# Filler products, an earlier q load and moved parameter steps in the first units of a fused attention and MoE kernel

## What was changed

The load of q goes out ahead of the loads of the two taus and of the embedding, which now follow it and still stand ahead of the load of q's tails. `busy(n)` puts n products of the identity with itself into a bank that is written anew later: 8 before the product that spreads the taus, 8 between the first three groups of turns and the first scores. `scale_emb` stands behind the split of pair 0 and ahead of the first maximum, instead of between the second maximum and the first mask. `place_params` stands behind the masks of unit 2 instead of ahead of them.

```diff
--- before.py
+++ after.py
@@ -63,6 +63,7 @@
 COVER = (GT * P + EXPERTS * (P - 1) + P - 1) // P
 LAST = 3
 WARM = 26
+FILL = 8
 GN = GT * P
 BIG = 1.0e30
 Q_LOADS, V_LOADS, SPREADS = 16 * 3, 16 * 4, 16 * 8
@@ -457,9 +458,12 @@
 
         @block.sync
         def _(sp):
-            for i, t in enumerate((tau, moe_tau)):
-                sp.dma_start(taus[0:1, i:i + 1], t.rearrange("(a n) -> a n", a=1)).then_inc(taus_in, 16)
-            load_q(sp, 0, 0, (const_ready, 1), lambda: sp.dma_start(emb_row[:, :], emb).then_inc(params_in, 16))
+            def first_params():
+                for i, t in enumerate((tau, moe_tau)):
+                    sp.dma_start(taus[0:1, i:i + 1], t.rearrange("(a n) -> a n", a=1)).then_inc(taus_in, 16)
+                sp.dma_start(emb_row[:, :], emb).then_inc(params_in, 16)
+
+            load_q(sp, 0, 0, (const_ready, 1), first_params)
             sp.dma_start(alpha_row[:, :], alpha.rearrange("(f p) -> f p", p=P)).then_inc(params_in, 16)
 
             def load_v(n, par):
@@ -684,7 +688,13 @@
                 return nc.tensor.transpose(dst, src, ident[0:n, 0:n])
 
 
+            def busy(n):
+
+                for _ in range(n):
+                    mm(bank[:, T_BANK[0], 0:P], ident[:, :], ident[:, :], True, True)
+
             pe.wait_ge(const_ready, 3)
+            busy(FILL)
             pe.wait_ge(taus_in, 32)
             mm(bank[:, M_BANK, 0:2], ones[0:1, :], taus[0:1, 0:2], True, True).then_inc(setup_pe, 1)
 
@@ -1411,14 +1422,12 @@
                         normalise(*((n, j - 4) if j >= 4 else (n - 1, j + UNITS - 4)))
                     if j < MAIN:
                         maxima(n, j, 1)
-                    if (n, j) == (0, 0):
-                        scale_emb()
-                    if (n, j) == (0, 2):
-                        place_params()
                     if job:
                         split(job[0], job[0] % 2, job[1])
                     for h in heads_of(j):
                         mask(n, j, h)
+                    if (n, j) == (0, 2):
+                        place_params()
                     if not (static(n) and j == 0):
                         inverse(*before(n, j))
                     if (n, j) == (0, 0):
@@ -1480,6 +1489,7 @@
 
             for g in range(GROUPS_PREP):
                 split(0, 0, g, FIRST_BANKS[g])
+            scale_emb()
             for n in range(PAIRS):
                 pair(n, n % 2, n // 2)
             inverse(PAIRS - 1, UNITS - 1)
```

## What the kernel has to compute

```python
scores = scale * np.matmul(q, k.transpose(0, 1, 3, 2))
thresh = np.max(scores, axis=-1, keepdims=True) - tau
scores = np.where(scores >= thresh, scores, -1000000000.0)
...
attn = attn / (np.sum(attn, axis=-1, keepdims=True) + 1e-09)
return np.matmul(attn, v).astype(np.float32)
...
en = expert_emb / (np.linalg.norm(expert_emb, axis=-1, keepdims=True) + 1e-06)
logits = xn @ en.T / tau
expert_idx = np.argmax(logits, axis=1)
...
    out[mask] = gate_w[mask, None] * (h @ w2[e])
...
h = x @ w_in
g = np.maximum(h, 0.0) + alpha * np.minimum(h, 0.0)
return (g @ w_out).astype(np.float32)
```

## The kernel as it stood

| what | us |
|---|---|
| median of three runs | 1067.75 (1067.6 to 1070.29) |
| the profiled execution | 1070.39, its span 1068.5 |
| TensorE busy, whole span | 1023.5 (96%) |
| VectorE busy | 535.1 (50%) |
| ScalarE busy | 390.0 (37%) |
| GpSimd busy | 336.8 (32%) |

### One profiled run, no edit

The page is one execution under the profiler, slowest core; times in us unless marked ns, Lnnn a source line. Parts: engine busy times, 40 slices in busy tenths (PEclk is TensorE's granted clock), DMA queues, the critical chain, the costliest instruction groups (busy, mean ns, idle before and its releaser), DMA issues.

```text
span 1068.5 us, 19367 instructions
## 1 busy us (share of the span) xinstructions
PE 1023.5 (96%) x6519; PEld 894.4 (84%) x6520; DVE 535.1 (50%) x1205; ACT 390.0 (37%) x812; POOL 336.8 (32%) x443
## 2 busy tenths in 40 slices
PE   6999999999999789999999998999999999999997
PEld 5888887888888668888888877989999999999996
DVE  5787887888788512211112224644444434434442
ACT  4567666666666222223222322322111111211111
POOL 2232334212113398599867271001010010100101
PEclk9899999999999899999999998999999999999999
DMA  6565677668634365556545245100000000000000
GB/s 172 132 146 128 157 192 176 168 161 199 141 92 130 142 208 189 172 170 203 198 159 187 87 162 165 50 1 30 30 30 30 1 29 29 29 0 0 30 1 30
DMA packets 103503, 116.38 MB, mean 109 GB/s; under 512 B 70268, under 2 KB 70300, under 8 KB 102916
## 3 DMA queue, kind: packets, MB, share of 16 engines
q1 hardware_dynamic: 88228, 87.51, 30.0%
q10 hardware_dynamic: 11056, 13.69, 4.0%
q0 software_dynamic: 4144, 14.20, 3.8%
HBM read 68.53 MB, written 18.82 MB: 82 GB/s over the span
## 4 chain that ended last, share of the span: by engine, by line
PE 86%; issue 6%; DVE 5%; POOL 1%; ACT 1%; DMA 0%; SPq 0%; POOLq 0%; ACTq 0%; DVEq 0%
PE bank L681 76%; PE bank L684 10%; DVE neg_max L1281 1%; DVE probs L1289 1%; DVE X L1320 1%; DVE x_tail_sb L1329 1%; POOL ring L584 0%; DMA qraw<-in_q 0%; DVE ring L1579 0%; POOL x_sorted L623 0%; POOL ring L582 0%; POOLq L85 0%; ACT ring L1215 0%; DVE q_st L1306 0%; POOL out L674 0%
## 5 line engine op out<-in xcount | busy, mean ns | idle before, releaser
L681 PE MATMUL bank<-x_hi,ring 128*128 128x384 f32 x768 | 210.7, 337 | 0.5 <-DVE act L1637 0.5
L681 PE MATMUL bank<-ring,g_hi 128*128 128x512 f32 x576 | 179.1, 392 | 0.0
L1223 ACT ACTIVATE g_hi<-act 128x384 fp32r<-128x384 f32 x96 | 50.4, 525 | 302.6 <-DVE act L1637 300.1
L584 POOL TENSOR_TENSOR ring<-stage,ring 128x2048 fp32r<-128x2048 f32 x32 | 147.3, 4602 | 4.7
L681 PEld LDWEIGHTS bank<-x_hi,ring 128*128 128x128 f32 x768 | 140.3, 188 | 4.3 <-DVE act L1637 0.9
L1057 ACT ACTIVATE probs<-bank,neg_max 128x576 f32<-128x576 f32 x144 | 106.7, 741 | 86.6 <-DVE neg_max L1281 79.1
L1281 DVE TENSOR_REDUCE neg_max<-bank 128x1 f32<-128x576 f32 x144 | 108.7, 755 | 53.8 <-PE bank L681 49.2
L681 PE MATMUL bank<-k_st,q_st 128*128 128x288 f32 (+5 forms) x696 | 127.2, 319 | 7.4 <-DVE probs L1289 4.1
L1634 DVE TENSOR_SCALAR neg<-bank,alpha_col 128x384 f32<-128x384 f32 x96 | 59.1, 616 | 144.1 <-PE bank L681 144.1
L681 PE MATMUL bank<-x_lo,ring 128*128 128x384 f32 x384 | 128.9, 336 | 0.0
L681 PEld LDWEIGHTS bank<-ring,g_hi 128*128 128x128 f32 x576 | 106.8, 188 | 18.7 <-DVE g_lo L1585 0.3
(11 more groups left out here) (181 smaller groups left out, 1413.4 us busy)
## 6 DMA issues: line engine op xcount, KB each, us to landing
stage<-in_moe_w SPq DMA_DIRECT2D x32, 1024.0 KB, 5.4
k_st<-k_both SPq DMA_DIRECT2D x60, 288.0 KB
x_row<-x_sorted ACTq DMA_DIRECT2D x23, 296.0 KB, 3.2
y_sorted<-y_row ACTq DMA_DIRECT2D x21, 256.5 KB, 2.7
q_st<-q_hi SPq DMA_DIRECT2D x30, 160.0 KB
q_st<-q_lo SPq DMA_DIRECT2D x30, 160.0 KB
qraw<-in_q SPq DMA_DIRECT2D x16, 256.0 KB, 3.7
vraw<-in_v SPq DMA_DIRECT2D x16, 256.0 KB, 4.8
```

The source lines that it names most:

```text
L584: nc.gpsimd.tensor_tensor(lo, src, hi.bitcast(F32), ALU.subtract).then_inc(piece_lo, 2)
L681: return nc.tensor.matmul(dst, lhsT, rhs, start=start, stop=stop)
L1223: nc.scalar.activation(g_hi[f % 3][:, :], act2[f % 2][:, :], ACT.Copy).then_inc(g_hi_ready, 1)
```

## A guess before measuring

TensorE was taken to set the pace past the first pair, and a chain of q's load, slow products and VectorE the prologue. Terms of about 2.9 us plus 0.6 us for the clock gave 1064.3 us, range 1060.3 to 1068.0.

## Timing with the edit

Run time went down by 0.52%.

The kernel after takes 1062.97 us in the median of five runs (1061.79 to 1064.65), against 1067.75 before: ratio 0.9948, 95% interval 0.9927 to 0.9968. The forecast was 1064.3 us, range 1060.3 to 1068.0. The profiled spans are 1068.5 us before and 1062.9 us after.

A forecast was written before the change was run, and what follows sets the result against it.

The forecast's parts named there:

- the forecast side: Whole kernel: faster than before at 0.50, the same at 0.44, slower at 0.06.
- the clock: TensorE's 0.50 clock from 31 to 33 us, costing about 3 us; one chance in five of avoiding it, counted 0.6 us.
- The parameter copies: VectorE, 27.14 to 27.64 us: moving the copies off the chain saves 0.5 us.
- The fillers: Prologue: delay VectorE's setup and q's first split 0.7 us; fast first scores give 0.5 us, warm unit 1 1.0 us.
- The embedding's scaling: VectorE, 14.26 to 15.79 us: moved ahead of the first maximum it fills 1.90 us of waiting, netting 1.4 us.
- time saved in the prologue should reach the end: Past the first pair TensorE sets the pace, busy 19.25 of 20 us from 40 to 60 us, so prologue savings carry through.
- The earlier load of q: Start of the prologue: small loads still precede q's tails, so at most a few tenths; counted as 0.2 us.

## Looking back

### Why the forecast held, and which of its terms were wrong

The time fell in the range and on the forecast side. The sum behind it, about 2.9 us and 0.6 us for the clock, was near the 4.8 us measured only by luck: a gain that it had not named made up for gains that did not arrive.

**What made the kernel faster.** Two things, of about 3 us each. One is the copies of the embedding's turned parameters on VectorE (`place_params`), moved behind the masks of unit 2. The other is the place of later code: the fillers lengthen TensorE's program, and a wait of about 3 us at 642 us, far behind the change, went away.

**The parameter copies** were forecast at 0.5 us, their own duration. That was the step that mis-sized the mechanism: the forecast left out what the copies themselves wait for. They need the turns of the embedding, which TensorE makes at 26.71 us, behind unit 1's product with v. VectorE in the kernel before, and then in a kernel with the copies behind the masks, no fillers and the embedding's scaling in its old place:

```profile
24.04 1.41 DVE L1281 TENSOR_REDUCE neg_max<-bank 128x1 f32<-128x576 f32 x2
27.14 0.17 DVE L1462 COPY alpha_col<-bank 128x16 f32<-128x16 f32 x1 [1.68 <-PE bank L684]
27.23 0.40 DVE L1466 COPY turner<-bank 64x32 f32<-64x32 f32 x2
27.66 0.82 DVE L1289 SCALAR_TENSOR_TENSOR probs<-bank,thresh,probs 128x576 f32<-128x576 f32 x1
```

```profile
24.60 1.42 DVE L1292 TENSOR_REDUCE neg_max<-bank 128x1 f32<-128x576 f32 x2
26.23 0.82 DVE L1300 SCALAR_TENSOR_TENSOR probs<-bank,thresh,probs 128x576 f32<-128x576 f32 x1 [0.21 <-ACT probs L1068]
```

Before, VectorE stood idle for 1.68 us, copied, and began unit 2's first mask 2.2 us after its maxima; with the copies behind, the mask follows the maxima after 0.2 us. So the mask came some 2 us too late, and TensorE stood idle for 1.45 us ahead of unit 3's scores. In the stretch right after, its granted clock was 0.50 to 0.60. Of two kernels without fillers and with a TensorE program of equal length, the one with the copies in their old place took 7.5 us for the three groups of products from unit 3's scores on, the one with the copies moved 4.1 us.

In device time the moved steps together can be read from four pairs of kernels that differ by them and are alike in fillers or waits: 0.0010 without either (0.9989 against 1), 0.0029 with 126 waits added that were already met (0.9977 against 1.0006), 0.0031 with fillers (0.9948 against 0.9979), 0.0045 with 30 such waits (0.9922 against 0.9967). Their mean is 0.0029, 3.1 us. The traces say the same: the last product of attention starts at 357.44 to 359.75 us in the five kernels with the copies in their old place and at 353.49 to 357.21 us in the eight with the copies moved (the mean is 3.6 us less; the kernel with moved weight loads is left out). That it is not the embedding's scaling is shown by the last pair with the scaling put back: still 0.0049 faster than the kernel with neither. What is left of the difference is the copies and the order of the loads, and the traces put it at the copies: all five with the copies in their old place show the idle time of 1.45 us and the slow stretch, and in all nine with the copies behind the masks there is no such idle time and the clock was 1.00 in every window from 27 to 37 us.

The forecast had seen the slow stretch and priced it at 3 us, but gave one chance in five that it would go. The error was to take it as a matter of luck: at this place it came and went with the idle time, in fourteen traces of fourteen. The Trainium skill describes the same in "TensorE: Matmul & The Clock Gate", section "HAM oscillation — how this bites in real kernels": a wait between bursts of products can send the engine back to half rate for the next burst, though the waits it tells of, of 3 to 5 us, are longer. The rows here show it after 1.45 us idle: the granted clock was 0.50, the level of 1.2 GHz, from 33 to 37 us in the slower of the two kernels, and its scores took 3.09 us where 1.77 were possible. Idle time alone does not decide it, however: a few microseconds later TensorE idled for 2.07 to 2.71 us in five of the traces, and in four of them the clock stayed at 1.00 from 36 to 42 us; in the fifth it was 0.72, after 2.37 us. What decides was not found.

**The fillers** were forecast to cost 0.7 us by holding back the tau product (the first scores came at 11.12 and, in a second trace, 11.65 instead of 10.44 us, so the sign was right and the size 0.7 to 1.2 us) and to give back 1.5 us in fast products. In the prologue they give nothing: the kernel without them ended attention at 354.64 us, with them at 354.35 and, in a second trace, 354.83. Unit 0 is fast with them (1.70 us instead of 3.02), but unit 1 is slow in both traces of this kernel (3.10 us). What they do is shift the code. Alone on the old kernel they gave a ratio of 0.9979, 2.2 us; thirty waits that were already met (so that they do nothing but lengthen the program), put at the end of attention where TensorE stands idle anyway, gave 0.9967, 3.5 us. In place of the fillers in the new kernel the same thirty waits gave 1063.17 us, against 1062.97 and 1063.83 with fillers. The wait of 2.55 to 3.42 us near 642 us was in all three traces of kernels whose TensorE program was as long as the old one, and in none of the eleven whose program was 960 bytes or more longer. With neither fillers nor waits the moved steps measured 0.9989 only, not to be told from no change. The forecast's sum had no term for this.

The profile also says what kind of wait it is. Its page counts the packets that bring instructions, on a queue of their own; the first line stands in the page of each of the three kernels with the wait (packets, MB, share), the second in that of each of the eleven without:

```profile
q8 instruction: 45, 0.74, 0.3%
```

```profile
q8 instruction: 44, 0.72, 0.3%
```

So the kernels with the wait fetch one block of 16 KB more, though their programs are the shorter ones. In all three a packet of this queue starts inside the wait: at 643.96 us in the kernel before (wait from 642.9 to 646.3), and at 641.30 and 646.55 us in the two others (641.2 to 643.8, 645.9 to 649.0). The packet itself takes 0.9 us; what fills the rest of the wait is not shown, nor does the page name the queue's engine. In the kernel after, the nearest such packet starts at 643.76 us, while TensorE works on. The code there is straight, on a first pass behind a conditional branch. The Trainium skill, "Runtime: NRT & Kernel Launch", section "Instruction fetch mechanics", says that instructions are fetched ahead in blocks in sequence, and that a taken branch out of the fetched blocks stalls the engine. A wait that comes and goes with the position of the code, and with one more block fetched, agrees with it; that the branch is the cause was not tested.

**The embedding's scaling** was forecast at 1.4 us. It did move unit 1's scores from 16.70 to 15.32 us when made alone, so the reading of the chain was right. The end did not follow: ratio 0.9922 with the move, 0.9918 without it. The step that failed was that time saved in the prologue should reach the end. At 36 us stands another limit. The next q cannot be split before the copies that spread the last q and k have landed, and two loads of 1 MB of expert weights were issued ahead of those copies on the same queue, at 18 to 19 us. A kernel that arrived 1.7 us sooner waited 2.37 us there and ended attention no sooner. In a kernel with 13 fillers in the second batch (1064.41 us) the two weight loads were moved behind those copies: the landing came at 32.0 us instead of 36.7, the wait was gone, and the kernel took 1059.64 us.

**The earlier load of q**, forecast at 0.2 us, did not help: the first turn of q started at 6.33 to 6.73 us in the four traces with the new order and no fillers, against 6.31 to 6.66 with the old one, for the turns also wait for the tails behind the small loads. The taus now land later: the product that spreads them started at 5.25 to 6.04 us instead of 2.96, with no filler ahead of it. So by the traces the new order holds that product back, and the first scores came at 10.26 to 11.01 us, against 10.12 to 10.47. The order of the loads was not tried by itself.

**What stays open.** The copies were not moved alone, so how the gain divides between them and the load order was not measured; the load order showed no gain in any trace, so the copies are likely to carry all. The four pairs lie between 1 and 5 us, so each 3 us is known to a microsecond or two. Why one kernel's clock first rises at 21 us and another's at 27 was not settled either, and it moves single traces by 1 to 3 us, more than the scaling is worth. Whether the fillers cost a little is within the intervals.

### What to carry to other kernels

Price a step on the chain by what it waits for as well as by its own length, and an idle time on TensorE by the slow stretch that can follow it: here 0.5 us of small VectorE work ahead of a mask, which itself waited 1.68 us for TensorE, stood for about 3 us. Small steps belong behind whatever TensorE waits for next. Before a gain in a prologue is added up, look a few units on for a limit that does not move with it, such as a DMA that must land; and keep early loads of far-off data behind the transfers that are needed next. Filler products should be tested against instructions of no effect elsewhere that lengthen the program alike, because a change at the start can add or remove a wait hundreds of microseconds later; the count of instruction packets on the page of the profile shows such a change at once.

### What the runs showed of the hardware

- TensorE can stand for 2.55 to 3.42 us on straight code with no semaphore or engine to wait for, while an instruction block is fetched: 45 instruction packets on its queue where the wait is, 44 where it is not. Whether it does changes with the length of the program ahead of it. The same code, 960 bytes further on, had no such wait in four traces, and thirty met waits on an old kernel were worth 0.33% of its time.
- A met semaphore wait on TensorE is not free: 126 of them took 6.39 us, 0.05 us each.
- After 1.45 us of idle time the granted clock of TensorE fell to 0.50 in five traces of five; after 2.07 to 2.71 us at another place it fell in one of five.
- The last of four copies of 288 KB within the on-chip memory landed 6.7 to 8.6 us after its issue in six traces with two loads of 1 MB issued ahead of them, and 5.8 us after it with the loads behind. With the loads ahead its start had little say in when it landed, 34.3 to 36.7 us in the eight traces that show it.
